# Normalising complex decays in a linear-attention kernel: one reciprocal for two halves of a slice

## The chip, the cores and the metric

The kernel runs on one core of one Trainium2 chip. The metric is the device time of one execution in microseconds (us). A core has TensorE (PE, matrix products), VectorE (DVE), ScalarE (ACT), GpSimd (POOL) and SyncE (SP, which here issues nearly all transfers); they run side by side and are ordered by semaphores alone. The on-chip memory has 128 partitions; "128x576" is 576 float32 numbers in each of them.

## The reference

A linear attention with complex decays is followed by two mixture-of-experts layers. The change lies in the attention, in the two lines that normalise the decays:

```python
B, H, S, D = 4, 8, 768, 48
mag = np.sqrt(a_re * a_re + a_im * a_im)
scale = np.minimum(mag, 0.999) / (mag + 1e-06)
a_re_n, a_im_n = (a_re * scale, a_im * scale)
for t in range(S):
    ar, ai = (a_re_n[:, :, t, :, None], a_im_n[:, :, t, :, None])
    new_re = ar * S_re - ai * S_im
    new_im = ar * S_im + ai * S_re
    kv = np.einsum('bhd,bhe->bhde', k[:, :, t], v[:, :, t])
    S_re, S_im = (new_re + kv, new_im)
    y[:, :, t] = np.einsum('bhd,bhde->bhe', q[:, :, t], S_re)
```

The output (3072 x 384) goes through a top-1 layer of 8 experts and a top-2 layer of 8 experts. The inputs are drawn with a_re between 0.85 and 0.95 and a_im around 0 with a spread of 0.1, so every magnitude is near 0.9.

## The kernel before

The sequence is cut into chunks of C = 96 steps, 8 chunks for each head. A *unit* u is two of the four batches: 2 x 8 heads x 8 chunks = 128 rows, one for each partition, each with its 96 steps of 48 numbers. There are NU = 2 units. The attention of a unit has these stages:

- **Normalise.** The decays of a unit are cut into NSC = 8 slices of SCJ = 12 steps, so a slice is 128x576 for the real and as much for the imaginary part. For each slice ACT squares both parts (lines 430 and 431, `squares`) into the two tiles t1 and t2, POOL adds them (line 374, `magnitude`), ACT takes the root in place (line 436, `root`), and DVE does the rest (lines 515 to 532, `normalise`): t2 = t1 + 1e-6, t2 = 1/t2, t1 = min(t1, 0.999) * t2, then the imaginary part (lines 528 and 531) and the real part (line 532) are multiplied by t1. In the profile t1 and t2 go by the name `stage` and the decays by `WL`, since they lie in rooms that have other uses. There are two pairs (t1, t2), so ACT squares slice kk once slice kk - 2 has been normalised (semaphore s_norm).
- **Scan.** 48 links of four short DVE instructions (lines 326 to 330, `scan`) multiply the decays up from the middle of a chunk to both ends; they are chained, and each works through the tile scan_t.
- **Stage.** The queries and keys are scaled by the products and transposed (DVE, POOL, ACT, PE).
- **State loop.** 16 steps n (`STEPS`, 8 chunks x 2 batches). In each, PE computes scores S (L704), outputs Y (L720, L721) and the chunk's contribution W (L731); DVE masks the scores into P (L594), adds the state X = W + Z (L604) and turns it (L612, L618), POOL does one product (L382, `diagonal`), SP moves X and loads V and the keys KN, ACT copies results out of PSUM.

For unit 0 the first two stages stand alone at the start. For unit 1 they are put into the state loop of unit 0: `squares_at(n)` gives ACT and POOL slice n in step n = 0 to 7, `norms_at(n)` gives DVE slice n - 1 in step n = 1 to 8, right behind X = W + Z (L604) and ahead of L612; from step 9 on the links of the scan follow. Each engine has its own list of instructions and works it off in this written order. After unit 1 come the two expert layers, which begin when the attention is done and take two thirds of the time.

Of the kernel before, what the change touches and what calls it, by code (L numbers as in the profile page):

```python
# [11 lines left out]
ALU = mybir.AluOpType  # L12
ACT = mybir.ActivationFunctionType
# [3 lines left out]
B, H, S, D = 4, 8, 768, 48  # L17
# [18 lines left out]
def attention_phase(nc, q, k, v, a_re, a_im, w_gate, x_dram, k_dram, L, WL, s_exp, experts, small, s_in, router):  # L36
# [10 lines left out]
    SCJ = 12  # L47
# [12 lines left out]
    with ExitStack() as ctx:  # L60
        def sb(name, shape, dt=F32):
            return ctx.enter_context(nc.sbuf_tensor(name, shape, dt))
# [4 lines left out]
        def sem(name):  # L67
            return ctx.enter_context(nc.semaphore(name))
# [9 lines left out]
        sq = sb("sq", [128, 2, 2, STJ, D])  # L78
        scan_t = sb("scan_t", [128, 2, 2, 2, D])

        g_row = scan_t[:, :, :, :, :].rearrange("p a b c d -> p (a b c d)").rearrange("p (a b) -> p a b", a=4)
        ident = sb("ident", [128, 128])
        mask = sb("mask", [C, C])
        sgn = sb("sgn", [W2, 1])
        GT_room = sb("GT", [128, 4, 128])
        GT = GT_room[0:W2]
        Gd = sb("Gd", [W2, UB * H, NC])
# [28 lines left out]
        nt = [[flat[:, (2 * i + j) * SCJ * D:(2 * i + j + 1) * SCJ * D].rearrange("p (a b) -> p a b", b=D)  # L116
               for j in range(2)] for i in range(2)]
# [10 lines left out]
        s_sq = sem("s_sq")  # L128
        s_add = sem("s_add")
        s_sqrt = sem("s_sqrt")  # L130
        s_norm = sem("s_norm")
        s_dve = sem("s_dve")
        s_scan_v = sem("s_scan_v")
# [6 lines left out]
        s_t = sem("s_t")  # L140
# [33 lines left out]
        RING = 1 + 4 * NST + 2 * STEPS  # L174

        def staged(gm):

            u, m = divmod(gm, NST)
            return u * RING + 1 + 4 * (m + 1)

        def states(u, n):

            return u * STATE_STEPS + n + 1
# [9 lines left out]
        def squares_at(n):  # L193

            return range(n, n + 1) if n < NSC else range(0)
# [7 lines left out]
        def chunk_of(n):  # L203
            return divmod(n, UB)
# [127 lines left out]
        def slice_of(m):  # L332


            j0 = m * STJ
            if j0 < MID:
                return j0, STJ, j0 + 1
            if j0 == MID:
                return j0 + 1, STJ - 1, j0 + 1
            return j0, STJ, j0  # L340

        def stage_slice(eng, src, which, gm, m, done):

            j, n, e = slice_of(m)
            o = j - m * STJ
            st = stage[:, gm % 2, which]
            if o:
                eng.tensor_copy(st[:, 0, 0:D], src[:, MID, :])
                eng.memset(st[:, 0, D:W2], 0.0)
            eng.tensor_tensor(st[:, o:o + n].rearrange("p j (c d) -> p c j d", c=2),  # L350
                              src[:, j:j + n, :].unsqueeze(1).to_broadcast([128, 2, n, D]),
                              E[:, :, e:e + n, :], ALU.mult).then_inc(done, 1)

        @block.gpsimd
        def _(g):
            g.memset(wg[:], 0.0).then_inc(s_wz, 1)
            g.memset(ident[:], 0.0).then_inc(s_init, 1)
            g.memset(mask[:], 1.0).then_inc(s_init, 1)
            g.memset(sgn[:], 1.0).then_inc(s_init, 1)
            g.wait_ge(s_init, 3)  # L360
            g.affine_select(out=ident[:], in_=ident[:], compare_op=ALU.not_equal, fill=1.0, base=0,
                            pattern=[[-1, 128]], channel_multiplier=1).then_inc(s_const, 1)

            g.affine_select(out=mask[:], in_=mask[:], compare_op=ALU.is_ge, fill=0.0, base=0,
                            pattern=[[1, C]], channel_multiplier=-1).then_inc(s_const, 1)

            g.affine_select(out=sgn[:], in_=sgn[:], compare_op=ALU.is_ge, fill=-1.0, base=D - 1,
                            pattern=[[0, 1]], channel_multiplier=-1).then_inc(s_const, 1)

            def magnitude(u, i):  # L370
                kk = u * NSC + i
                t1, t2 = nt[kk % 2]
                g.wait_ge(s_sq, 2 * (kk + 1))
                g.tensor_tensor(t1, t1, t2, ALU.add).then_inc(s_add, 1)

            def diagonal(u, n):

                c, bl = chunk_of(n)
                g.wait_ge(s_sum, states(u, n))
                if states(u, n) > 1:  # L380
                    g.wait_ge(s_z, states(u, n) - 1)
                g.tensor_tensor(Zd, X[:], Gd[:, bl * H:(bl + 1) * H, c:c + 1].to_broadcast([W2, H, D]),  # L382
                                ALU.mult).then_inc(s_zd, 1)

            for i in range(NSC):
                magnitude(0, i)
            for u in range(NU):
                g.wait_ge(s_scan_v, 2 * MID * (u + 1))
                for m in range(NST + 1):
                    gm = u * NST + m  # L390
                    if m < NST:
                        n = slice_of(m)[1]
                        g.wait_ge(s_abs2, gm + 1)
                        g.tensor_tensor(sq[:, gm % 2, 0, 0:n, :], sq[:, gm % 2, 0, 0:n, :], sq[:, gm % 2, 1, 0:n, :],
                                        ALU.add).then_inc(s_abs, 1)
                    if m == 0:
                        g.wait_ge(s_qk, 32 * (u + 1))
                        continue
                    m, gm = m - 1, gm - 1
                    if m * STJ >= MID:  # L400
                        j, n, e = slice_of(m)
                        g.wait_ge(s_inv, gm + 1)
                        g.tensor_tensor(K[:, j:j + n, :], K[:, j:j + n, :], sq[:, gm % 2, 0, 0:n, :],
                                        ALU.mult).then_inc(s_sc, 1)
                    if gm >= 2:
                        g.wait_ge(s_t, staged(gm - 2))
                        g.wait_ge(s_ks[gm % 2], 16 * (gm // 2))
                    g.wait_ge(s_sc, gm + 1)
                    stage_slice(g, K, 1, gm, m, s_stk)
                for n in range(STEPS):  # L410
                    if n < STATE_STEPS:
                        diagonal(u, n)
                    if u + 1 < NU:
                        for i in squares_at(n):
                            magnitude(u + 1, i)

        @block.scalar
        def _(act):
# [14 lines left out]
            def root(u, i):  # L433
                kk = u * NSC + i
                act.wait_ge(s_add, kk + 1)
                act.activation(nt[kk % 2][0], nt[kk % 2][0], ACT.Sqrt).then_inc(s_sqrt, 1)

            for i in range(NSC):
                if i:
                    root(0, i - 1)  # L440
                squares(0, i)
            root(0, NSC - 1)
            for u in range(NU):
# [44 lines left out]
                for n in range(STEPS):  # L488
                    g = u * STEPS + n
                    act.wait_ge(s_y, g + 1)  # L490
                    for o in range(2):
                        at = slice(ODD * o, ODD * o + D)
                        last = act.activation(YT[g % 2][at], Y[at, 0:HP * C].rearrange("p (h c) -> p h c", c=C), ACT.Copy)
# [12 lines left out]
        def _(dve):  # L506
            link = 0

            def normalise(u, i):
                nonlocal link  # L510
                kk, m = u * NSC + i, SC_ORDER[i]
                t1, t2 = nt[kk % 2]
                er, ei = [E[:, x, m * SCJ:(m + 1) * SCJ, :] for x in range(2)]
                dve.wait_ge(s_sqrt, kk + 1)
                dve.tensor_scalar(t2, t1, 1e-6, None, ALU.add).then_inc(s_dve, 1)
                link += 1
                dve.wait_ge(s_dve, link)
                dve.reciprocal(t2, t2).then_inc(s_dve, 1)
                link += 1
                dve.wait_ge(s_dve, link)  # L520
                dve.scalar_tensor_tensor(out=t1, in0=t1, scalar=0.999, in1=t2, op0=ALU.min,
                                         op1=ALU.mult).then_inc(s_dve, 1)
                link += 1
                dve.wait_ge(s_dve, link)

                conj = max(0, min(SCJ, MID + 1 - m * SCJ))
                if conj:
                    dve.scalar_tensor_tensor(out=ei[:, 0:conj], in0=ei[:, 0:conj], scalar=-1.0, in1=t1[:, 0:conj],
                                             op0=ALU.mult, op1=ALU.mult)
                if conj < SCJ:  # L530
                    dve.tensor_tensor(ei[:, conj:], ei[:, conj:], t1[:, conj:], ALU.mult)
                dve.tensor_tensor(er, er, t1, ALU.mult).then_inc(s_norm, 1)
# [6 lines left out]
            for u in range(NU):  # L539
                dve.wait_ge(s_scan_v, 2 * MID * (u + 1))  # L540
                for i, j in ((0, C - 1), (1, 0)):
                    last = dve.tensor_copy(g_row[:, 2 * i:2 * i + 2].rearrange("p a (r d) -> p a r d", r=2),  # L542
                                           E[:, :, j:j + 1, :].to_broadcast([128, 2, 2, D]))
# [1007 lines left out]
```

## Time and profile before

| | us |
|---|---|
| three runs, median (lowest to highest) | 1547.76 (1541.86 to 1548.41) |
| the profiled execution, its own time | 1547.34 |
| its span, first to last instruction | 1545.5 |
| PE busy | 1202.7 (78%) |
| DVE busy | 792.9 (51%) |
| ACT busy | 450.1 (29%) |
| POOL busy | 454.5 (29%) |
| mean granted TensorE clock | 0.909 |

The span is the stretch between the first and the last instruction; the profiled execution's time is 1.8 us longer. A busy share is an average over stages with different limits. The busy tenths in 40 slices of 38.6 us each show where DVE is the busy engine:

```
PE   0005587746768758999999983699999999999997
DVE  8988699989423376442222219942442534432221
ACT  3106433127212332232333324122222222222221
POOL 2007522018201112332222210132443434333331
```

The first three slices are the normalising and the scan of unit 0 (to 117 us), up to the middle of the fifth (176 us) unit 0 is staged, and the state loop of unit 0 with the preparation of unit 1 reaches to the ninth (to 337 us).

### The profile page before, as it was taken

What the parts mean: (1) busy time and instruction counts of PE and PEld (TensorE: products, weight loads), DVE (VectorE), ACT (ScalarE), POOL (GpSimd) and SP (SyncE); (2) the same over time, 40 slices, a digit from 0 to 9 for tenths busy, and PEclk for the clock granted to TensorE, in tenths of its full rate; (3) what the DMA queues carried; (4) which work ended last, traced back from release to release, by engine and by line L of the source; (5) the groups of instructions that cost most, each with busy time, mean ns of one, the idle gap of its engine ahead of it and who ended that gap; (6) DMA issues with size and microseconds to landing.
All of it is one profiled execution on the core that took longest, in us unless ns stands there. A gap on an engine that the chain in (4) does not pass through costs nothing. (4 is left out here: it accounts for less than half of the span.)

```text
span 1545.5 us, 26497 instructions
## 1 busy us (share of the span) xinstructions
PE 1202.7 (78%) x7793; PEld 1088.3 (70%) x7794; DVE 792.9 (51%) x1364; ACT 450.1 (29%) x851; POOL 454.5 (29%) x415
## 2 busy tenths in 40 slices
PE   0005587746768758999999983699999999999997
PEld 0003587644667647889999973688888888899996
DVE  8988699989423376442222219942442534432221
ACT  3106433127212332232333324122222222222221
POOL 2007522018201112332222210132443434333331
PEclk9999978758768859999999996799999999999999
DMA  9201483312384323211111006014234131311110
GB/s 287 45 0 72 138 263 83 72 35 91 125 252 96 101 101 126 89 36 34 37 36 32 18 15 235 26 54 139 92 105 140 59 127 55 130 59 57 54 46 1
DMA packets 106855, 137.56 MB, mean 89 GB/s; under 512 B 60678, under 2 KB 82909, under 8 KB 106288
## 3 DMA queue, kind: packets, MB, share of 16 engines
q1 hardware_dynamic: 91280, 98.98, 21.1%
q0 software_dynamic: 15520, 37.89, 7.8%
q8 instruction: 30, 0.49, 0.1%
q14 instruction: 25, 0.20, 0.0%
HBM read 100.66 MB, written 35.78 MB: 88 GB/s over the span
## 5 line engine op out<-in xcount | busy, mean ns | idle before, releaser
L1075 PE MATMUL G<-WH,hH 128*128 x688 | 241.3, 351 | 11.0 <-DVE hL L1443 11.0
L1075 PE MATMUL G<-WLr,hH 128*128 x688 | 234.0, 340 | 0.0
L1075 PE MATMUL G<-WH,hL 128*128 x688 | 233.8, 340 | 0.0
L1059 PE MATMUL G<-WH,xH 128*128 x516 | 214.5, 416 | 16.5 <-DVE xL L1436 11.0
L1059 PE MATMUL G<-WLr,xH 128*128 x516 | 206.6, 400 | 0.0
L1059 PE MATMUL G<-WH,xL 128*128 x516 | 206.3, 400 | 0.0
L1164 ACT ACTIVATE hH<-TH 128x512 fp32r<-128x512 f32 x172 | 93.5, 596 | 356.1 <-PE TH L1084 356.1
L1169 ACT ACTIVATE room<-G 128x512 f32<-128x512 f32 x172 | 102.8, 598 | 278.5 <-PE G L1059 278.5
L990 POOL DMA_INDIRECT xg<-x,idx x86 | 109.0, 1268 | 214.8 <-PE TX L1046 107.8
L1436 DVE TENSOR_TENSOR xL<-TX,xH 128x384 fp32r<-128x384 f32 x86 | 47.8, 556 | 242.1 <-ACT xH L1159 239.9
L1075 PEld LDWEIGHTS G<-WH,hH 128*128 128x128 f32 x688 | 130.4, 190 | 13.1 <-issue 13.1
L1075 PEld LDWEIGHTS G<-WLr,hH 128*128 128x128 f32 x688 | 130.7, 190 | 0.0
L1075 PEld LDWEIGHTS G<-WH,hL 128*128 128x128 f32 x688 | 130.2, 189 | 0.0
L1456 DVE SCALAR_TENSOR_TENSOR room<-G,smap,part 128x384 f32<-128x384 f32 x55 | 33.9, 617 | 186.6 <-PE G L1075 96.7
L1059 PEld LDWEIGHTS G<-WH,xH 128*128 128x128 f32 x516 | 98.8, 191 | 39.6 <-issue 19.4
L1443 DVE TENSOR_TENSOR hL<-TH,hH 128x512 fp32r<-128x512 f32 x172 | 110.6, 684 | 30.5 <-ACT hH L1164 30.5
L1001 POOL DMA_INDIRECT part<-out_dram,idx x55 | 74.7, 1357 | 140.0 <-DMA out_dram<-room,idx 132.2
L1059 PEld LDWEIGHTS G<-WH,xL 128*128 128x128 f32 x516 | 98.6, 191 | 23.8
L1059 PEld LDWEIGHTS G<-WLr,xH 128*128 128x128 f32 x516 | 98.9, 192 | 20.0
L1006 POOL DMA_INDIRECT out_dram<-room,idx x55 | 56.2, 1022 | 190.6 <-DVE room L1456 179.6
L689 PE MATMUL T<-ident,stage 128*96 128x128 f32 x384 | 61.7, 313 | 53.1 <-POOL stage L350 26.6
L680 PE MATMUL T<-ident,scan_t 128*96 128x128 f32 x8 | 2.2, 425 | 125.9 <-DVE scan_t L542 125.9
(255 smaller groups left out, 2091.7 us busy)
## 6 DMA issues: line engine op xcount, KB each, us to landing
WL<-in_moe_w_dram SPq DMA_DIRECT2D x26, 1536.0 KB, 6.7
k_scaled<-stage SPq DMA_DIRECT2D x32, 288.0 KB, 2.1
KN<-k_scaled SPq DMA_DIRECT2D x28, 288.0 KB, 3.8
WL<-in_a_re_dram SPq DMA_DIRECT2D x16, 288.0 KB, 4.7
WL<-in_a_im_dram SPq DMA_DIRECT2D x16, 288.0 KB, 5.4
WL<-in_q_dram SPq DMA_DIRECT2D x2, 2304.0 KB, 11.6
WL<-in_k_dram SPq DMA_DIRECT2D x2, 2304.0 KB, 14.7
V<-in_v_dram SPq DMA_DIRECT2D x32, 144.0 KB, 3.8
```

What stands on the lines that cost most here:

```text
L680: last = pe.transpose(t[0:W2, i * 128:(i + 1) * 128], g_row[:, i, :], ident[:])
L689: last = pe.transpose(t[0:W2, i * 128:(i + 1) * 128], stage[:, gm % 2, which, HJ * hf + i, :], ident[:])
L990: g.indirect_dma_start(out=xg[:], out_offset=None, in_=x_in, in_offset=at_rows(t), bounds_check=N - 1, oob_is_err=False).then_inc(s_xg, 16)
L1001: g.indirect_dma_start(out=part[:], out_offset=None, in_=x_out, in_offset=at_rows(t), bounds_check=N - 1, oob_is_err=False).then_inc(s_pg, 16)
L1006: g.indirect_dma_start(out=x_out, out_offset=at_rows(t), in_=y, in_offset=None, bounds_check=N - 1, oob_is_err=False).then_inc(s_sc, 16)
L1059: m = pe.matmul(G1[j][:], x[:, k * 128:(k + 1) * 128], w[:, bass.ds(slot, 1), at], start=(n == 0), stop=(n == 3 * KD - 1))
L1075: m = pe.matmul(G2[:, 0:DM], x[:, k * 128:(k + 1) * 128], w[:, bass.ds(slot, 1), at], start=(n == 0), stop=(n == 3 * KF - 1))
L1164: act.activation(hH[:, j * 512:(j + 1) * 512], TH[j][:], ACT.Copy).then_inc(s_hh, 1)
L1169: act.activation(h[:, j * 512:(j + 1) * 512], G1[j][:], ACT.Relu).then_inc(s_h, 1)
L1436: dve.tensor_tensor(xL[:], TX[:, 0:DM], xH[:].bitcast(F32), ALU.subtract).then_inc(s_xt, 1)
L1443: dve.tensor_tensor(hL[:, at], TH[j][:], hH[:, at].bitcast(F32), ALU.subtract).then_inc(s_ht, 1)
L1456: dve.scalar_tensor_tensor(out=y, in0=G2[:, 0:DM], scalar=w, in1=part[:], op0=ALU.mult, op1=ALU.add).then_inc(s_y, 1)
```

## The change

The slice's tile t1 holds roots. It is now seen as two halves, x_a (its first 288 columns) and x_b (its last 288). ACT writes root + 1e-6 into t2 itself, as a second activation (Identity with the bias `eps`, a tile that POOL fills once), in place of DVE's line 515. DVE multiplies the two halves of t2 with each other (288 columns, into `both`, which lies in the room of scan_t), takes the reciprocal of that product (288 columns in place of 576), multiplies both halves of t2 by it (one instruction of 576 columns, `both` read twice), and thereby has in each half of t2 the reciprocal of the *other* half. The minimum and product then run as two instructions of 288 columns, crossed. What follows (lines 528 to 532 before) is unchanged. ACT has a wait for its own root, s_root, ahead of the second activation, and one for `eps` ahead of everything; DVE, ahead of the first slice of unit 1, has a wait on s_t, since scan_t was read by transposes of unit 0.

```diff
--- before.py
+++ after.py
@@ -78,10 +78,12 @@
         sq = sb("sq", [128, 2, 2, STJ, D])
         scan_t = sb("scan_t", [128, 2, 2, 2, D])
 
+        both = scan_t[:, :, :, :, :].rearrange("p a b c d -> p (a b c d)")[:, 0:SCJ * D // 2]
         g_row = scan_t[:, :, :, :, :].rearrange("p a b c d -> p (a b c d)").rearrange("p (a b) -> p a b", a=4)
         ident = sb("ident", [128, 128])
         mask = sb("mask", [C, C])
         sgn = sb("sgn", [W2, 1])
+        eps = sb("eps", [128, 1])
         GT_room = sb("GT", [128, 4, 128])
         GT = GT_room[0:W2]
         Gd = sb("Gd", [W2, UB * H, NC])
@@ -128,6 +130,8 @@
         s_sq = sem("s_sq")
         s_add = sem("s_add")
         s_sqrt = sem("s_sqrt")
+        s_root = sem("s_root")
+        s_eps = sem("s_eps")
         s_norm = sem("s_norm")
         s_dve = sem("s_dve")
         s_scan_v = sem("s_scan_v")
@@ -353,6 +357,7 @@
 
         @block.gpsimd
         def _(g):
+            g.memset(eps[:], 1e-6).then_inc(s_eps, 1)
             g.memset(wg[:], 0.0).then_inc(s_wz, 1)
             g.memset(ident[:], 0.0).then_inc(s_init, 1)
             g.memset(mask[:], 1.0).then_inc(s_init, 1)
@@ -433,8 +438,12 @@
             def root(u, i):
                 kk = u * NSC + i
                 act.wait_ge(s_add, kk + 1)
-                act.activation(nt[kk % 2][0], nt[kk % 2][0], ACT.Sqrt).then_inc(s_sqrt, 1)
-
+                t1, t2 = nt[kk % 2]
+                act.activation(t1, t1, ACT.Sqrt).then_inc(s_root, 1)
+                act.wait_ge(s_root, kk + 1)
+                act.activation(t2, t1, ACT.Identity, bias=eps[:]).then_inc(s_sqrt, 1)
+
+            act.wait_ge(s_eps, 1)
             for i in range(NSC):
                 if i:
                     root(0, i - 1)
@@ -512,14 +521,23 @@
                 t1, t2 = nt[kk % 2]
                 er, ei = [E[:, x, m * SCJ:(m + 1) * SCJ, :] for x in range(2)]
                 dve.wait_ge(s_sqrt, kk + 1)
-                dve.tensor_scalar(t2, t1, 1e-6, None, ALU.add).then_inc(s_dve, 1)
+                if u and i == 0:
+                    dve.wait_ge(s_t, u * RING - RING + 1)
+                halves = [t.rearrange("p (x a) b -> p x (a b)", x=2) for t in (t1, t2)]
+                (s_a_, s_b_), (x_a, x_b) = [(h[:, 0], h[:, 1]) for h in halves]
+                dve.tensor_tensor(both, x_a, x_b, ALU.mult).then_inc(s_dve, 1)
                 link += 1
                 dve.wait_ge(s_dve, link)
-                dve.reciprocal(t2, t2).then_inc(s_dve, 1)
+                dve.reciprocal(both, both).then_inc(s_dve, 1)
                 link += 1
                 dve.wait_ge(s_dve, link)
-                dve.scalar_tensor_tensor(out=t1, in0=t1, scalar=0.999, in1=t2, op0=ALU.min,
-                                         op1=ALU.mult).then_inc(s_dve, 1)
+                dve.tensor_tensor(halves[1], halves[1], both.unsqueeze(1).to_broadcast([128, 2, SCJ * D // 2]),
+                                  ALU.mult).then_inc(s_dve, 1)
+                link += 1
+                dve.wait_ge(s_dve, link)
+                for of, inverse in ((s_a_, x_b), (s_b_, x_a)):
+                    last = dve.scalar_tensor_tensor(out=of, in0=of, scalar=0.999, in1=inverse, op0=ALU.min, op1=ALU.mult)
+                last.then_inc(s_dve, 1)
                 link += 1
                 dve.wait_ge(s_dve, link)
```

## Rows read from the trace of the kernel before

**Rows 1.** DVE's waits, 0 to 117 us (engine line waited for: total, times, longest).

```profile
DVE stage L515 <- ACT stage L436: 4.7, 1, 4.7
```

**Rows 2.** DVE's waits, 176 to 267 us.

```profile
DVE X L604 <- PE W L731: 5.7, 4, 2.7
```

**Rows 3.** Timeline of the first slice and the first link (start, duration, engine, line).

```profile
8.01 0.46 DVE L515 TENSOR_SCALAR stage<-stage 128x576 f32<-128x576 f32 x1 [4.66 <-ACT stage L436]
...
59.38 0.25 DVE L326 TENSOR_TENSOR scan_t<-WL 128x96 f32<-128x96 f32 x1
```

**Rows 4.** Timeline, one slice of unit 0 in steady state.

```profile
27.32 0.45 DVE L515 TENSOR_SCALAR stage<-stage 128x576 f32<-128x576 f32 x1
...
27.50 0.68 ACT L430 ACTIVATE stage<-WL 128x576 f32<-128x576 f32 x1 [2.97 <-DVE WL L532]
...
27.81 3.75 DVE L518 RECIPROCAL stage<-stage 128x576 f32<-128x576 f32 x1
...
28.83 1.40 POOL L374 TENSOR_TENSOR stage<-stage 128x576 f32<-128x576 f32 x1 [5.01 <-ACT stage L431]
...
30.26 0.68 ACT L436 ACTIVATE stage<-stage 128x576 f32<-128x576 f32 x1 [1.51 <-POOL stage L374]
...
31.60 0.76 DVE L521 SCALAR_TENSOR_TENSOR stage<-stage 128x576 f32<-128x576 f32 x1
...
33.07 0.75 DVE L532 TENSOR_TENSOR WL<-WL,stage 128x576 f32<-128x576 f32 x1
```

**Rows 5.** Timeline, instructions of half length (288 elements) on DVE.

```profile
120.05 1.95 DVE L554 RECIPROCAL sq<-sq 128x288 f32<-128x288 f32 x1 [3.45 <-POOL sq L394]
...
122.04 0.46 DVE L557 TENSOR_TENSOR WL<-WL,sq 128x288 f32<-128x288 f32 x1
...
122.53 0.76 DVE L350 TENSOR_TENSOR stage<-WL 128x576 f32<-128x576 f32 x1
...
122.58 1.98 POOL L350 TENSOR_TENSOR stage<-WL 128x576 f32<-128x576 f32 x1 [1.88 <-DVE WL L557]
```

**Rows 6.** Timeline, DVE and POOL beside each other.

```profile
170.04 1.40 POOL L350 TENSOR_TENSOR stage<-WL 128x576 f32<-128x576 f32 x1 [0.17 <-POOL WL L403]
...
171.03 1.03 DVE L350 TENSOR_TENSOR stage<-WL 128x576 f32<-128x576 f32 x1
...
278.08 0.89 POOL L382 TENSOR_TENSOR sq<-X,Gd 96x384 f32<-96x384 f32 x1 [9.67 <-DVE X L604]
...
278.19 0.99 DVE L327 TENSOR_TENSOR scan_t<-WL 128x192 f32<-128x192 f32 x1
```

**Rows 7.** Source view of POOL's additions L374 (duration ns min/median/max).

```profile
L374 POOL TENSOR_TENSOR stage<-stage x16: 1395/1398/1411, 5.9 to 250.7; 128x576 f32<-128x576 f32 x16
```

**Rows 8.** Timeline, steps 4, 6, 7 and 8 of unit 0 (DVE, POOL, PE).

```profile
222.59 0.45 DVE L515 TENSOR_SCALAR stage<-stage 128x576 f32<-128x576 f32 x1
...
225.39 1.40 POOL L374 TENSOR_TENSOR stage<-stage 128x576 f32<-128x576 f32 x1 [1.66 <-ACT stage L431]
...
240.25 0.55 DVE L604 TENSOR_TENSOR X<-W,Z 96x384 f32<-96x384 f32 x1 [0.33 <-PE W L731]
...
249.58 0.45 DVE L515 TENSOR_SCALAR stage<-stage 128x576 f32<-128x576 f32 x1
...
250.69 1.40 POOL L374 TENSOR_TENSOR stage<-stage 128x576 f32<-128x576 f32 x1
...
255.09 2.58 PE L731 MATMUL W<-V,KN 128*96 128x48 f32 x16 [3.21 <-DMA KN<-k_scaled]
...
257.97 0.54 DVE L604 TENSOR_TENSOR X<-W,Z 96x384 f32<-96x384 f32 x1
```

**Rows 9.** Groups of ACT, 0 to 345 us (busy, mean ns, idle before).

```profile
L464 ACT ACTIVATE QT<-T 96x384 f32<-96x384 f32 x33 | 16.0, 535 | 4.6 <-PE T L689 4.5
...
L430 ACT ACT_TABLE_LOAD x1 | 1.3, 1283 | 0.8 <-PEq L1539 0.8
...
L436 ACT ACT_TABLE_LOAD x1 | 1.3, 1283 | 0.0
```


## Prediction

> **What bounds the kernel now.** I read the busy tenths first: in the first three slices and again in slices five to nine DVE is the busy engine, and all that the change touches lies there. Then DVE's waits stretch by stretch. From 0 to 117 us DVE waits once for work of this part, 4.7 us for the first root [rows 1]; after that it is never idle until the scan of unit 0 ends. So in unit 0 each microsecond of DVE work is one of the kernel's. From 8.01 to 59.38 us eight slices take 6.42 us each [rows 3].
>
> The state loop of unit 0 is different. There DVE does one slice in each of the steps 1 to 8 and waits four times for W, 5.7 us in all [rows 2]: in some steps DVE sets the pace, in others the keys KN, which SP requests behind the previous state, and PE, which then makes W at half clock. From 267 us on, where the scan of unit 1 fills the steps, the waits of DVE are empty again up to 337 us, so what the loop has gained by step 9 is kept. The expert layers behind it start from the attention's end and move with it as a block: their own work isn't touched.
>
> **The change, one slice in unit 0.** Times within a slice count from the issue of its first DVE instruction. Now: L515 is issued at 0, L518 at 0.49 (27.32 to 27.81), L521 at 4.28 (31.60), L532 at 5.75, the next slice at 6.42 [rows 4]. A dependent successor starts 0.04 us after the end of its predecessor (27.81 + 3.75 = 31.56, then 31.60); two independent neighbours overlap by 0.09 us (31.60 + 0.76 + 0.04, and 0.67 on to 33.07). Removed are 0.49 + 3.79 + 0.80 = 5.08 us.
>
> Added on DVE, with half-length prices from the stage behind the scan [rows 5]: a product of 288 columns, 0.46 + 0.04 = 0.50; a reciprocal of 288, 1.95 + 0.04 = 1.99 (120.05 to 122.04); a product of 576 with one operand read twice, 0.76 + 0.04 = 0.80, as L350, which also reads one operand twice; and two crossed instructions of 288, independent of each other, 0.37 + 0.50 = 0.87. That makes 4.16 us, so 0.92 us less for a slice and 5.50 us in place of 6.42. The two halves cost one more fixed part than one whole did; that is inside the 0.87.
>
> On ACT a second activation of 576 columns is added, 0.68 us as its neighbours, starting 0.03 behind the root: 0.71 us. Is it hidden? ACT squares slice kk from 0.18 on, POOL adds from 1.51 to 2.91, the root is at 2.94 (27.50, 28.83, 30.26 against 27.32) [rows 4]; with the second activation t2 is ready at 4.33, 1.2 us ahead of the new end of the slice at 5.50. Hidden in seven slices; in the first nothing covers it, since DVE stands waiting there [rows 1, 3]: 0.71 us lost. The memset and the two waits on s_eps and s_t cost nothing: ACT's first square waits for its data until 4.5 us anyway, and the transposes of unit 0 were done long before step 1. Bounds for these two: 0 and 0.2 us. The added wait s_root holds up what is queued behind it on ACT: in unit 0 the next squares, which wait for DVE longer, and in the loop the copies of Y, due 0 to 3 us after the root; they are wanted by PE only after W, which itself waits for KN in steps 6 and 8. Nothing taken, 0.5 us at most.
>
> **What the shorter reciprocal uncovers.** All 16 additions L374 take 1.395 to 1.411 us [rows 7]: none is ever disturbed. Every one lies beside the reciprocal, an instruction with one input. Where DVE and POOL both work on two inputs, one stands still: POOL's L350 runs from 170.04 to 171.44, and DVE's L350, issued at 171.03, takes 1.03 us in place of 0.76 and ends 0.62 us after POOL [rows 5, 6]; L327 at 278.19 takes 0.99 us beside L382 and ends 0.21 after it [rows 6]. The other way round, POOL's L350 at 122.58, 0.05 us behind DVE's, takes 1.98 us and ends 1.27 us after it [rows 5]. (The Trainium skill, page "SBUF — State Buffer", section "Who interferes with whom", has this as a rule: a VectorE instruction with two inputs in SBUF and a GpSimd instruction that reads SBUF take a shared port as an exclusive lock, and the later one is blocked for the whole of the other. It speaks against this change, since the cheap instruction now is the one that needed no lock; without it the sum below would be the first rival's, and so far the trace agrees.)
>
> After the change the reciprocal covers only 0.50 to 2.45, and at 2.49 the product of 576 is issued, with POOL's addition on until 2.91. By the first pair of rows it ends at 2.91 + 0.62 = 3.53 in place of 3.25: 0.29 us lost. This holds for slices 1 to 6, beside which the additions of slices 2 to 7 run; the addition of slice 1 ends ahead of it, and slice 7 has none. Unit 0: 8 x 0.92 = 7.4, less 6 x 0.29 = 1.7, less 0.7: **5.0 us gained** (bounds: 6.7 with no lock; 3.2 if the product lost 0.6 each time, the most that one undisturbed remainder can be).
>
> **Unit 1, in the loop.** Here the addition comes where ACT's list puts it. In step 4, where DVE began right after a late W, it begins 2.80 us after the slice; in step 7 1.11 us [rows 8]; the other steps lie between. At 2.80 the product (2.49 to 3.25) has the port, POOL gets it next and holds it until 3.25 + 1.27 = 4.52, and the first crossed instruction, due at 3.29, ends at about 4.52 + 0.32 = 4.84 rather than 3.75: a loss of 1.1 us against 0.92 saved. That is -0.2 us in steps 1, 4 and 6. In step 7 the addition is over at 2.51 and costs nothing. And what DVE saves counts only up to W: X of step 6 already waits 0.33 us for W, and W of step 8 ends at 255.09 + 2.58 = 257.67, 0.30 us ahead of X at 257.97 [rows 8], so step 7 can hand on 0.3 and steps 1, 3 and 5, followed by waits for W, nothing. Step 8 has no addition and hands on 0.9. Sum: 0.9 + 0.3 + 0.2 (step 2) - 0.4 (steps 4, 6) = **1.0 us**; bounds -1.0 (five steps at -0.2) and 7.4 (all eight in full).
>
> Total 5.0 + 1.0 = 6.0 us against the profiled execution's 1547.3: 1541.3. That execution lies 0.4 below the median of the runs shown, so **1541.5 us** is my time, 0.4% less.
>
> **Rivals.** (1) The additions don't touch the new instructions, because the port is given up earlier or ACT's list shifts them. Unit 0 then gives 6.7, the loop up to 4 x 0.92 = 3.7 from the steps that no W follows: 10.4 us, 1537. For it: in unit 0 the two overlap by only 0.4 us. Against: rows 6. Chance 0.22. (2) The additions come late, in the gap between two-input instructions, in all slices: then 14 slices lose 0.2, two win 0.9, and the first root costs 0.7, 1.7 us lost, **1549**. It decides from an addition that begins later than 2.49 after the slice. Against: the chain in unit 0 starts with the end of the previous slice and gives 1.51 every time. Chance 0.07. (3) ACT changes tables between root and Identity. A load is 1.28 us [rows 9]; two of them in a slice of unit 0 put t2 at 2.91 + 4 us = 6.9, above 6.42: 0.5 x 7, plus 2.0 at the first slice, plus some 2 for delayed copies in the loop: about 7.5 us lost, **1555**. Decided by whether the trace has more than the two loads there are. Against: copies (L464) and roots alternate now and only two loads stand in the first 345 us. Chance 0.04. (The Trainium skill, "ScalarE: Activation LUTs", section on table sets, says that the cheap functions, identity by name, are in every set; by it this rival is dead.) (4) The gain isn't handed on: the loop gives -1 or the expert layers take some back, since their granted clock differs from run to run. 1545, chance 0.09.
>
> My forecast holds 0.58. The three runs shown lie 6.5 us apart, as much as the effect, so I reach on both sides: 1536.5 to 1547.5. No change is what lies within 0.5%, 7.7 us, about what can be told apart here. Faster than that needs rival 1, or the forecast with a fast median: 0.30. Slower needs rival 3 or a slow median: 0.05. Within: 0.65.
>
> **What would show it.** Reciprocals of 1.95 us, 16 of them; slices 5.50 us apart where nothing collides and 5.8 in slices 1 to 6; the product of 576 columns at 1.04 us there rather than 0.76; the first slice starting at 8.7 us; the first link of the scan at about 54.4 rather than 59.4 us; in the loop L374 with durations above 1.41 us in the steps after a late W; two table loads. The waits of DVE for W in the loop grow. I am wrong if the slices are even at 5.5 us, if the loop ends more than 2 us earlier by itself, or if DVE waits for ACT in unit 0 after the first slice.

## The result: 0.4 to 0.6% faster, as a sum of four terms, two of which were sized wrongly

The first measurement, seven executions of each kernel, gives a median of 1536.61 us (1530.50 to 1542.71) against 1547.51 (1541.86 to 1548.41): ratio 0.9943, 95% interval 0.9921 to 0.9966, or 10.9 us. A later one, with twelve executions of the changed kernel and 29 of the kernel before, gives 1538.25 against 1544.19: ratio 0.9960, interval 0.9945 to 0.9976, or 5.9 us. The intervals overlap from 0.9945 to 0.9966. In the stages that the change touches the profile shows about 6 us; why the first measurement showed more stays open. The prediction was 1541.5 us, 6 us less, in a range from 1536.5 to 1547.5; the first median lies 0.1 us inside that range, the second well inside.

| | before | after |
|---|---|---|
| profiled execution: its time / span | 1547.34 / 1545.5 | 1542.71 / 1540.9 |
| DVE's first instruction of the first slice | 8.01 | 10.18 |
| first link of the scan of unit 0 | 59.38 | 55.78 |
| first link to the first X (L604, L622 after) of unit 0 | 125.3 | 123.9 |
| first X to the tenth, start to start | 82.12 | 79.77 |
| tenth X to the end of the scan of unit 1 | 70.0 | 70.0 |
| tenth X to the last X of unit 1 | 256.1 | 258.3 |
| last X of unit 1 to the end of the span | 1022.6 | 1023.2 |
| DVE busy | 792.9 | 783.9 |
| mean granted TensorE clock | 0.909 | 0.909 |

The profiled execution is the slowest of the seven. What the change does stands in two lines: 3.6 us up to the first link, in unit 0, and 2.4 us from the first X to the tenth, in the loop; 6.0 together. The scan behind them hands it on (70.0 and 70.0). The other lines hold stages that the change leaves as they are, and they differ from run to run. From the first link to the first X this profile gains another 1.5 us, but over the ten profiles shown here that stretch takes 123.8 to 126.3 us. From the tenth X to the last X of unit 1 it loses 2.2 us, and there the ten profiles lie between 251.6 and 258.3. From the last X to the end of the span (522.93 to 1545.5 before, 517.67 to 1540.9 after) it loses 0.6. Together that is the 4.6 us by which the span is shorter. The kernel before has one profile, so whether the change also gains or loses in those stages cannot be told from it.

Line numbers behind line 78 are shifted: in the changed kernel L379 is POOL's addition, L442 the root, L444 the Identity, L528 the product of the halves, L531 the reciprocal, L534 the product of 576 columns, L539 the crossed pair, L387 POOL's product of the state (L382 before), L622 is X = W + Z and L749 is W. These are the numbers of the changed kernel; the experiments shift some of them again.

A steady slice of unit 0 in the timeline of the changed kernel, which answers to [rows 4]:

```profile
15.66 0.45 DVE L528 TENSOR_TENSOR scan_t<-stage 128x288 f32<-128x288 f32 x1
15.84 0.68 ACT L435 ACTIVATE stage<-WL 128x576 f32<-128x576 f32 x1 [1.55 <-DVE WL L550]
16.15 1.95 DVE L531 RECIPROCAL scan_t<-scan_t 128x288 f32<-128x288 f32 x1
...
17.17 1.40 POOL L379 TENSOR_TENSOR stage<-stage 128x576 f32<-128x576 f32 x1 [4.40 <-ACT stage L436]
18.14 1.05 DVE L534 TENSOR_TENSOR stage<-stage,scan_t 128x576 f32<-128x576 f32 x1
...
19.22 0.83 DVE L539 SCALAR_TENSOR_TENSOR stage<-stage 128x288 f32<-128x288 f32 x2
...
21.50 0.45 DVE L528 TENSOR_TENSOR scan_t<-stage 128x288 f32<-128x288 f32 x1
```

The reciprocal takes 1.95 us in place of 3.75. The addition on POOL starts 1.51 us after the slice, as before, but now it outlasts the reciprocal, which ends at 2.44 after the slice: at 18.14 the product is issued while POOL works until 18.57, takes 1.05 us and ends at 19.19, 0.62 behind POOL. The last slice, which has no addition beside it, shows the undisturbed price (and the first link behind it):

```profile
50.31 0.45 DVE L528 TENSOR_TENSOR scan_t<-stage 128x288 f32<-128x288 f32 x1
50.80 1.95 DVE L531 RECIPROCAL scan_t<-scan_t 128x288 f32<-128x288 f32 x1
52.78 0.76 DVE L534 TENSOR_TENSOR stage<-stage,scan_t 128x576 f32<-128x576 f32 x1
53.58 0.83 DVE L539 SCALAR_TENSOR_TENSOR stage<-stage 128x288 f32<-128x288 f32 x2
...
55.78 0.25 DVE L330 TENSOR_TENSOR scan_t<-WL 128x96 f32<-128x96 f32 x1
```

From 50.31 to 55.78 are 5.47 us; the six slices from 15.66 to 50.31 take 5.78 us each.

The start of the list of ACT, in the same view, holds what the prediction did not have:

```profile
4.60 1.28 ACT L435 ACT_TABLE_LOAD   x1 [4.60 <-DMA WL<-in_a_im_dram]
...
5.89 0.68 ACT L435 ACTIVATE stage<-WL 128x576 f32<-128x576 f32 x1
...
7.17 1.28 ACT L442 ACT_TABLE_LOAD   x1
...
8.66 0.68 ACT L442 ACTIVATE stage<-stage 128x576 f32<-128x576 f32 x1 [0.21 <-POOL stage L379]
...
9.38 0.78 ACT L444 ACTIVATE stage<-stage,eps 128x576 f32<-128x576 f32 x1
...
10.18 0.46 DVE L528 TENSOR_TENSOR scan_t<-stage 128x288 f32<-128x288 f32 x1 [6.83 <-ACT stage L444]
```

The first table load waits until 4.60 us for the first decays, and the square behind it waits for nothing more. Before, it was the square that waited, with the load over since 2.09:

```profile
0.81 1.28 ACT L430 ACT_TABLE_LOAD   x1 [0.81 <-PEq L1539]
4.53 0.68 ACT L430 ACTIVATE stage<-WL 128x576 f32<-128x576 f32 x1 [2.44 <-DMA WL<-in_a_im_dram]
```

The first slice so starts at 10.18, not at the predicted 8.7.

In the state loop the slice of step 1, where X came late, has the addition behind the product:

```profile
188.41 0.45 DVE L528 TENSOR_TENSOR scan_t<-stage 128x288 f32<-128x288 f32 x1
...
190.88 0.76 DVE L534 TENSOR_TENSOR stage<-stage,scan_t 128x576 f32<-128x576 f32 x1
...
191.22 1.68 POOL L379 TENSOR_TENSOR stage<-stage 128x576 f32<-128x576 f32 x1 [1.66 <-ACT stage L436]
...
191.68 1.91 DVE L539 SCALAR_TENSOR_TENSOR stage<-stage 128x288 f32<-128x288 f32 x2
```

POOL waits for the product, gets its turn before the crossed pair, and the pair takes 1.91 us in place of 0.83. DVE's waits from 176 to 262 us, which answer to [rows 2], show less waiting for W than before (5.7 us), where more was predicted; a second profile of the same kernel has 6.8 us in 6 waits, so this sign decides nothing:

```profile
DVE X L622 <- PE W L749: 5.0, 4, 2.8
```

The source views of the three instructions give the range over the 16 slices, 32 halves (duration ns, min/median/max):

```profile
L534 DVE TENSOR_TENSOR stage<-stage,scan_t x16: 758/972/1466, 12.7 to 254.4; 128x576 f32<-128x576 f32 x16
...
L539 DVE SCALAR_TENSOR_TENSOR stage<-stage x32: 445/456/1540, 13.5 to 255.6; 128x288 f32<-128x288 f32 x32
...
L379 POOL TENSOR_TENSOR stage<-stage x16: 1396/1399/1681, 7.2 to 245.1; 128x576 f32<-128x576 f32 x16
```

### The profile page after: what moved, and what is told of

Its sections match the earlier page's. It is cut to its first block and busy times, and to the rows that moved or that the text cites. A ratio compares the mean times of both kernels' runs of the same rounds, so it can differ in the third digit from the quotient of the medians.

```text
span 1540.9 us, 26548 instructions
## 1 busy us (share of the span) xinstructions
PE 1198.2 (78%) x7793; PEld 1082.6 (70%) x7794; DVE 783.9 (51%) x1396; ACT 463.4 (30%) x867; POOL 455.8 (30%) x416
```

## The experiments

All are edits of the changed kernel. "First link" is the start of the first link of the scan of unit 0, "loop" the time from the first to the tenth X of unit 0, both from the profile of the run.

| | first link | loop | median | ratio to the kernel before (95%) |
|---|---|---|---|---|
| before | 59.38 | 82.12 | 1542.86 and 1544.19 | |
| changed kernel, second measurement | 55.76 | 79.80 | 1538.25 | 0.9960 (0.9945 to 0.9976) |
| wait for eps late | 54.41 | 78.86 | 1535.14 | 0.9950 (0.9934 to 0.9966) |
| eps added on DVE | 55.74 | 87.34 | 1543.12 | 0.9999 (0.9979 to 1.0020) |
| POOL's addition a memset | 53.70 | 77.19 | one run | |
| early square | 53.88 | 80.88 | 1534.37 | 0.9937 (0.9913 to 0.9961) |
| halves in unit 0 only | 55.74 | 78.89 | 1536.61 | 0.9954 (0.9937 to 0.9971) |
| squares ahead of the rows | 55.79 | 76.62 | 1537.57 | 0.9951 (0.9935 to 0.9968) |
| three mends combined | 52.66 | 77.14 | 1532.66 | 0.9931 (0.9907 to 0.9954) |

The kernel before was timed twice more beside these: 1542.86 us beside the eps and memset kernels and the early square, 1544.19 us beside the other four. All ratios lie within 1% of 1. The first link repeats to 0.1 us from run to run. The loop repeats to about 1 us either way: 79.77 and 79.80 for the changed kernel, and 78.86 and 80.88 with the wait for eps late and with the early square, neither of which was meant to change it; its first step alone, which has no slice on DVE, took from 7.2 to 8.6 us in these runs. The medians repeat to 2 or 3 us. So verdicts on single terms rest on the first link and on durations of instructions, not on medians, and each loop figure is one profile.

**The start: is it the table load?**

```diff
-            act.wait_ge(s_eps, 1)
             for i in range(NSC):
...
                 act.activation(t1, t1, ACT.Sqrt).then_inc(s_root, 1)
+                if kk == 0:
+                    act.wait_ge(s_eps, 1)
                 act.wait_ge(s_root, kk + 1)
```

> The wait on s_eps is moved from the head of ACT's list to just ahead of the first Identity; nothing else. Theory A (the extra wait pushed ACT's first table load behind the wait for the first decays, so 1.28 us of load came onto the path): the load starts at about 0.8 us again, DVE's first product at 8.8 us in place of 10.18, the first link of the scan at 54.4 us in place of 55.78, the total 1.4 us shorter (less than the total can show). Rival B (the later start is the Identity and its bias alone, the load was hidden before and is still): no shift, first product at 10.2 us.

Measured, in the timeline of this kernel:

```profile
0.81 1.28 ACT L435 ACT_TABLE_LOAD   x1 [0.81 <-PEq L1558]
4.46 0.68 ACT L435 ACTIVATE stage<-WL 128x576 f32<-128x576 f32 x1 [2.36 <-DMA WL<-in_a_im_dram]
...
5.73 1.28 ACT L442 ACT_TABLE_LOAD   x1
...
8.81 0.46 DVE L529 TENSOR_TENSOR scan_t<-stage 128x288 f32<-128x288 f32 x1 [5.45 <-ACT stage L446]
```

The load is back at 0.81 us, DVE starts at 8.81 in place of 10.18, and the first link is 1.37 us earlier. Theory A holds: 1.28 of it is the load, the rest mostly that the decays landed 0.14 us earlier in this run. The two timelines also show what happened. POOL had filled `eps` at 0.91 us, so that wait was over early in both kernels. What the load waited for in the changed kernel is the transfer of the decays, and the square behind it had no wait left; with one wait ahead of the first square it is the other way round. All six profiles with the wait for eps at the head of the list have the load at 4.45 to 4.63 us, all four without it at 0.81. How the compiler shares out two waits between the load and the square is read from this and not from its output.

**The longer product and pair: does POOL's read do it?** The addition is replaced by a write of the same size; the sum is left out, so that the decays are normalised by the real part alone.

```diff
-                g.tensor_tensor(t1, t1, t2, ALU.add).then_inc(s_add, 1)
+                g.memset(t2, 0.5).then_inc(s_add, 1)
```

> POOL's addition of the squares is replaced by a memset of the second square's tile (POOL writes and reads nothing there); the sum is left out, the decays are therefore normalised by the real part alone. Theory A (a lock between two instructions that both read two operands): with no reader on POOL every product of 576 columns takes 0.76 us and the crossed pair 0.83 us in both places; slices 5.5 us apart; in the state loop no pair of 1.91 us; the ten steps of the loop from the first X to the tenth are 2 to 3 us shorter. Rival B (not the read but POOL being busy, or ACT's writes): 1.05 and 1.91 us stay.

Source views of this kernel, to be held against those of the changed one above:

```profile
L534 DVE TENSOR_TENSOR stage<-stage,scan_t x16: 757/758/759, 12.3 to 251.3; 128x576 f32<-128x576 f32 x16
...
L539 DVE SCALAR_TENSOR_TENSOR stage<-stage x32: 450/455/460, 13.1 to 252.5; 128x288 f32<-128x288 f32 x32
```

All 16 products take 0.76 us and all 32 halves 0.46. First link 53.70, loop 77.19. In unit 0 this does not separate the read from the shorter stay: the memset takes 0.58 us, starts at 1.49 after the slice and ends at 2.07, so that it does not meet the product there. In step 1 of the loop it does, in the timeline of this kernel:

```profile
190.19 0.76 DVE L534 TENSOR_TENSOR stage<-stage,scan_t 128x576 f32<-128x576 f32 x1
190.22 0.58 POOL L379 MEMSET stage<- 128x576 f32 x1 [1.35 <-ACT stage L436]
```

The whole memset lies beside the product of 576 columns, and neither is held up (0.58 us is what the memset takes in unit 0 too). So POOL being busy, and writing, is not what delays; what an addition has beyond it is that it reads. It is one place in one run, and that the read alone does it is argued from it. The next run leaves the addition as it is and moves it only.

**The same addition, earlier.** In unit 0 ACT waited with both squares for the end of the slice before the last. t2 is free earlier, once the crossed pair has read it.

```diff
                 if kk >= 2:
+                    act.wait_ge(s_ei, kk - 1)
+                act.activation(t2, E[:, 1, ...], ACT.Square).then_inc(s_sq, 1)
+                if kk >= 2:
                     act.wait_ge(s_norm, kk - 1)
                 act.activation(t1, E[:, 0, ...], ACT.Square).then_inc(s_sq, 1)
-                act.activation(t2, E[:, 1, ...], ACT.Square).then_inc(s_sq, 1)
...
                 if conj < SCJ:
-                    dve.tensor_tensor(ei[:, conj:], ei[:, conj:], t1[:, conj:], ALU.mult)
+                    last = dve.tensor_tensor(ei[:, conj:], ei[:, conj:], t1[:, conj:], ALU.mult)
+                last.then_inc(s_ei, 1)
```

> ACT squares the imaginary part first, into t2, as soon as the imaginary part of the slice before the last has been scaled (new semaphore s_ei), and only the other square waits for s_norm; POOL's addition so begins 0.9 after the slice in place of 1.5 in unit 0. Theory A: it ends at 2.3, ahead of the product at 2.49; products 0.76 us in all eight slices, slices 5.50 apart, first link at 54.0 to 54.1 us in place of 55.78. Rival B: products stay at 1.05, first link at 55.8. In the state loop nothing moves under either, since there ACT's place in the step sets the addition. Total 1.7 us shorter under A.

The same slice as shown for the changed kernel, in this one's timeline:

```profile
15.51 0.45 DVE L531 TENSOR_TENSOR scan_t<-stage 128x288 f32<-128x288 f32 x1
...
16.39 1.40 POOL L380 TENSOR_TENSOR stage<-stage 128x576 f32<-128x576 f32 x1 [3.77 <-ACT stage L439]
...
17.98 0.76 DVE L537 TENSOR_TENSOR stage<-stage,scan_t 128x576 f32<-128x576 f32 x1
...
21.05 0.45 DVE L531 TENSOR_TENSOR scan_t<-stage 128x288 f32<-128x288 f32 x1
```

POOL's addition, the same 1.40 us, now ends at 17.79, ahead of the product at 17.98, and the product takes 0.76 us. First link at 53.88: 1.9 us earlier than the changed kernel, 0.15 of it from the first decays arriving sooner in this run (4.45 in place of 4.60 us). In the loop the longest product and half stay (1.47 and 1.54 us), as both theories had it. With this run and the one before, the longer products of unit 0 are shown to be a collision in time with POOL's addition.

**What ACT's part is worth.** DVE adds the constant as before, the halves stay.

```diff
-                act.activation(t1, t1, ACT.Sqrt).then_inc(s_root, 1)
-                act.wait_ge(s_root, kk + 1)
-                act.activation(t2, t1, ACT.Identity, bias=eps[:]).then_inc(s_sqrt, 1)
-
-            act.wait_ge(s_eps, 1)
+                act.activation(t1, t1, ACT.Sqrt).then_inc(s_sqrt, 1)
...
+                dve.tensor_scalar(t2, t1, 1e-6, None, ALU.add).then_inc(s_dve, 1)
+                link += 1
+                dve.wait_ge(s_dve, link)
                 dve.tensor_tensor(both, x_a, x_b, ALU.mult).then_inc(s_dve, 1)
```

> The crossed halves stay, but DVE adds 1e-6 itself as before (one tensor_scalar of 576 columns ahead of the product); ACT's Identity is gone. Theory A (POOL's addition and DVE's two-input product block each other): each slice is 0.49 longer, but the addition (1.51 to 2.91 after the slice's start) now lies wholly beside the reciprocal (0.98 to 2.93), so every product of 576 columns takes 0.76 us and slices are 5.99 us apart in place of 5.76; DVE starts at 8.0 us and the first link at 55.9 us, within 0.2 us of the changed kernel: ACT's part of the change is worth nothing in unit 0. Rival B (the product is slow beside any ACT work on the same tiles, or for a reason of its own): it keeps 1.05 us, slices 6.28 us apart, first link at 57.9 us.

In unit 0 it came as expected: 55.74 against 55.78. What DVE does more for a slice is covered by what it no longer loses to POOL and at the start, where with the wait for eps the load is back at 0.81 us as well. But the whole kernel has no gain left, ratio 0.9999 (0.9979 to 1.0020), and this I had not foreseen. The loop takes 87.3 us, more than before the change. Its timeline:

```profile
229.23 0.45 DVE L525 TENSOR_SCALAR stage<-stage 128x576 f32<-128x576 f32 x1
...
229.38 0.99 POOL L387 TENSOR_TENSOR sq<-X,Gd 96x384 f32<-96x384 f32 x1 [7.95 <-DVE X L622]
229.71 2.34 DVE L528 TENSOR_TENSOR scan_t<-stage 128x288 f32<-128x288 f32 x1
...
230.34 1.39 POOL L379 TENSOR_TENSOR stage<-stage 128x576 f32<-128x576 f32 x1
...
232.08 1.95 DVE L531 RECIPROCAL scan_t<-scan_t 128x288 f32<-128x288 f32 x1
```

The product of 288 columns takes 2.34 us in place of 0.46. POOL's product of the state (L387) is issued beside tensor_scalar and takes 0.99 us; DVE's product stands behind it, and POOL's addition, next in POOL's list, is served before DVE too: the product ends at 232.05, 0.32 us behind POOL's second instruction. Steps 4 to 7 take 10.3 us each. In the changed kernel DVE's second instruction is the reciprocal, which these two don't touch. So with the halves in place, ACT's part is worth nothing in unit 0 and 7.5 us in the loop (87.34 to 79.8), more than the loop's whole gain.

**What the halves are worth in the loop.**

```diff
+                if u == 0:
...
+                else:
+                    dve.reciprocal(t2, t2).then_inc(s_dve, 1)
+                    link += 1
+                    dve.wait_ge(s_dve, link)
+                    dve.scalar_tensor_tensor(out=t1, in0=t1, scalar=0.999, in1=t2, op0=ALU.min, ...)
...
```

> The crossed halves are used for unit 0 only; in unit 1, that is in the state loop, DVE takes the whole reciprocal of ACT's root + 1e-6 and multiplies the minimum by it. A slice in the loop is then 3.79 + 0.80 + 1.34 = 5.93 us, an addition that begins 1.1 to 2.2 after it lies beside the reciprocal, one at 2.8 costs about 0.4. Theory A (in the loop the halves lose to POOL's addition most of what they save): first X to tenth takes 79 to 81 us, the same as the changed kernel's 79.8 within 1 us. Rival B (the halves are what gained in the loop): it is 2 us longer than the changed kernel's. First link at 55.8 under both.

The loop takes 78.9 us, 0.1 below the range of theory A, and the ratio is 0.9954, the same as the changed kernel's 0.9960 within the intervals. The slice of step 7 in its timeline:

```profile
243.53 3.74 DVE L545 RECIPROCAL stage<-stage 128x576 f32<-128x576 f32 x1
...
243.69 0.84 POOL L387 TENSOR_TENSOR sq<-X,Gd 96x384 f32<-96x384 f32 x1 [5.68 <-DVE X L631]
...
244.74 1.40 POOL L379 TENSOR_TENSOR stage<-stage 128x576 f32<-128x576 f32 x1 [0.21 <-ACT stage L436]
```

Both POOL instructions lie beside the long reciprocal, and the product of the state takes 0.84 us in place of 0.99. In the loop the crossed halves saved nothing that could be measured; the constant on ACT did it, as far as one profile of each kernel tells (82.1 with neither, 78.9 with the constant alone, 78.9 to 80.9 with both).

**Moving the addition in the loop.**

```diff
                     if u + 1 < NU:
                         for i in squares_at(n):
                             squares(u + 1, i)
                             root(u + 1, i)
+                    if n:
+                        rows_of_x(n - 1)
+                        gate_rows(n - 1)
```

The three lines of `if n:` stood ahead of the squares; they are moved, not added.

> In the state loop ACT does the squares, root and Identity of a slice right behind the copies of Y, ahead of the copies of the previous step's rows; nothing else. Theory A: POOL's addition then mostly ends before the product of 576 columns is issued; pairs of 1.91 us vanish, first X to tenth takes 77 to 78.5 us in place of 79.8 (77.2 was measured with POOL's addition taken away). Rival B: ACT, waiting for the addition, delays the rows' copies, PE's transposes run short of banks and the steps get longer than 79.8.

Loop 76.6 us, 0.4 below the expected range and 3.2 below the changed kernel measured beside it. Source view of this kernel:

```profile
L539 DVE SCALAR_TENSOR_TENSOR stage<-stage x32: 448/454/459, 13.5 to 252.0; 128x288 f32<-128x288 f32 x32
```

No half above 0.46 us: theory A. The medians of this pair, 1537.57 and 1538.25, show 0.7 us of these 3; the loop of unit 1 varies by more than that from run to run, and whether the rest is lost behind the loop is not shown.

**Second measurement of the changed kernel, and the mends together.**

> The changed kernel unaltered, timed in five rounds beside the kernel before, for a closer ratio and a second profile. If the two terms found in the profiles (unit 0: 3.6 us up to the first link; the steps from the first X to the tenth: 2.4 us) are all there is, the difference of the medians is about 6 us, ratio 0.996; if something behind the attention gains as well, it stays near the 10.9 us of the first measurement, ratio 0.993.

5.9 us, what the two terms of the profile add up to; the 10.9 us of the first measurement are not repeated. Both intervals hold 6 us (5.3 to 12.2 us then, 3.7 to 8.5 now).

> The three mends together: wait on s_eps behind the first squares, the square of the imaginary part early, and in the loop squares ahead of the rows' copies. Theory A: DVE's first product at 8.8 us, eight slices of 5.50 us, first link at 52.7 us (before 59.4, changed kernel 55.8), first X to tenth 77 to 78.5 us; in all 10 to 11 us of the kernel before, 4 to 5 us more than the changed kernel. Rival B: the mends overlap or the loop doesn't keep them, so that it equals the changed kernel.

First product at 8.83 us, first link 52.66, loop 77.1, median 1532.66: 11.5 us below the kernel before and 5.6 below the changed kernel beside it. Source view:

```profile
L538 DVE TENSOR_TENSOR stage<-stage,scan_t x16: 757/758/759, 11.3 to 250.0; 128x576 f32<-128x576 f32 x16
```

All sixteen products are undisturbed. This version is ahead of both kernels: its interval against the kernel before (0.9907 to 0.9954) hardly overlaps that of the changed one.

## Why the prediction held, and which terms were off

**DVE's work in a slice.** Right: predicted 5.50 us undisturbed, measured 5.47; the parts 0.49, 1.98, 0.80 and 0.86 against 0.50, 1.99, 0.80 and 0.87.

**The collision in unit 0.** Right: product 1.05 us (predicted 1.04), ending 0.62 behind POOL, in slices 1 to 6, and not in the first and the last. (Two slips beside it change nothing: of the 16 additions before, those at 5.87 and 186.15 us have no slice beside them, so 14 lie beside the reciprocal; and the lower bound for unit 0 adds up to 3.1, not 3.2.) The eight slices take 45.60 us (10.18 to 55.78), predicted 45.7. (The Trainium skill, "SBUF — State Buffer", section "Who interferes with whom": a VectorE instruction with two inputs and a GpSimd one that reads exclude each other for a whole instruction. The runs agree in timing.) That POOL, held up, is served ahead of DVE's next instruction is what cost most in the loop (pairs of 1.91 us) and in the run with eps on DVE (2.34 us).

**The start.** This step failed. The sum had 0.7 us for the Identity and held that the wait on s_eps costs nothing, at most 0.2. Measured is 2.17 us later: 0.80 for the Identity (it takes 0.78 rather than 0.68), 1.29 for the table load, and 0.07 because the first decays landed later in this run. The run with the wait moved gave the load back. My argument was that ACT's first square waits for its data until 4.5 us anyway. That covered the wait for eps itself, but not what stood in the same cover: rows 9 list the load as 1283 ns, and I did not ask what hid it. Unit 0 therefore gained 3.6 us and not 5.0.

**The loop.** Predicted 1.0, measured 2.4 (2.3 in the second profile), and so one of the prediction's own signs of being wrong came true: the loop ends more than 2 us earlier by itself. The mechanism of the collision was right: pairs of 1.91 us, 1.08 longer, predicted 1.1, and products of up to 1.47 us (1.75 in the second profile). But the steps were not those of the profile before: late additions came in steps 1, 3 and 5 in place of 1, 4 and 6, in the second profile pairs of 1.91 us in steps 1 and 3. Steps 6 to 8 took 8.06, 8.16 and 7.93 us where before they took 8.87, 8.85 and 8.86: 2.4 us, against a predicted 1.0 (-0.2, 0.3 and 0.9). In step 7 I had capped the gain by W, which took 2.58 us before [rows 8], at a granted clock of 0.57 from 255.0 to 257.7 us. In the changed kernel's timeline, at a granted clock of 1.00 from 249.8 to 251.5 us:

```profile
249.88 1.56 PE L749 MATMUL W<-V,KN 128*96 128x48 f32 x16 [0.73 <-DMA KN<-k_scaled]
...
251.47 0.55 DVE L622 TENSOR_TENSOR X<-W,Z 96x384 f32<-96x384 f32 x1
```

PE waited only 0.73 us for KN in place of 3.21 and did W in 1.56 us. W does end right ahead of X, so the cap was there, only lower. The second profile of the same kernel has the same step with the old cap:

```profile
249.17 2.80 PE L749 MATMUL W<-V,KN 128*96 128x48 f32 x16 [2.97 <-DMA KN<-k_scaled]
```

There X waits 0.97 us for W, step 7 takes 8.97 us, more than before the change, steps 6 to 8 gain 1.0 together, as predicted, and the other 1.4 us come from steps 0 to 5. So which steps gain changes from run to run, with the time at which KN lands and with the granted clock (0.50 here). A cap read from one step of one profile was taken as fixed; that is what the term had wrong. How much too small it was is less sure: the kernel before has one profile, and the loop repeats to about 1 us. And the change gained there by the constant on ACT and not by the halves, which the prediction's sum did not tell apart.

**Handing on.** Right: from the tenth X to the end of the scan 70.0 us in both. Rival 4, by which the loop gives nothing or the expert layers take some back, did not come: the loop gained, and the layers took 0.6 us in a stretch of 1023.

**The sum.** 5.0 + 1.0 was predicted, 3.6 + 2.4 is there: two errors of 1.4 us cancel. The total is right partly by luck: that the start was 1.4 us dearer is shown by experiment, that the loop gave as much more is of the size of its scatter. That the first median still fell into the range is a matter of 0.1 us. Of the rivals, table reloads between root and Identity are out (two loads, as before); additions that collide nowhere are the combined version, which shows that rival's size: 6.7 us up to the first link (6.7 worked out) and 5.0 in the loop (3.7 worked out). The rival of late additions in every slice (rival 2) appeared in three steps only.

## What to carry to other kernels

When an instruction is shortened or replaced by several, list what ran beside it on the other engines and ask whether it gets on with what is there now: a long one-input reciprocal was the shelter of POOL's additions, and moving the neighbour can win back what the meeting costs (1.75 us in unit 0 for moving one square). A new wait at the head of an engine's list can shift a hidden load onto the path; put it right ahead of its first use. And in a loop that alternates between two bounds, a price read from one step of one profile belongs neither to that step of the changed kernel nor to the next run.

## What the runs showed of the hardware that I had not expected

- Two instructions of POOL in a row can be served ahead of one of DVE: a product of 288 columns took 2.34 us instead of 0.46 (eps on DVE, steps 4 to 7).
- An instruction of DVE with one input can hold POOL up too: POOL's product of the state took 0.99 us beside tensor_scalar (steps 1 to 8 of the kernel before, and with eps on DVE), and 0.84 us in step 0 without a slice or beside the long reciprocal (halves in unit 0 only).
- A write of POOL and a product of DVE with two inputs pass each other undisturbed: 0.58 and 0.76 us in the memset run, once.
- With a second wait ahead of the first activation, the first table load began with the data at 4.60 us in place of 0.81, and its 1.28 us came onto the path.
- The Identity of 576 columns with its bias in a tile takes 0.78 us, the square and the root without one 0.68. Function and bias differ at once, so which of them costs the 0.1 us is not shown.
